# Seven block products for x@w_a and x@w_b, one pass for x2 from a single-precision g, and a new order of the first tiles

## The diff under test

Each pair j of feature blocks of w_a and w_b, but for the first two pairs of the first third, is computed from seven block products in place of eight (84 matmuls for 96), with the same banks, seeds and sums as the third stage. For this VectorE makes four sums of weight blocks for a pair (sum_ab) and four sums of blocks of x for a third (sum_x), and the weights are split in blocks of 512 columns in a ring of ten (low_ab). g is kept in single precision (pair_g), and its HI and LO are made in a ring of three while x2 is made in one pass over all eight banks. w_out is loaded into raw, in 12 pieces for a third. In the last phase of a third that has a successor, VectorE and ScalarE make the blocks of x for it. x is kept in single precision (xf) beside the seven split blocks. At the start tile 2 is scored before tile 0 is turned, the first weights are no longer copied by GpSimd, the loads stand in another order, and the units of the first two pairs run first over half 0 and then over half 1.

In make_pair, make(n, s, bank, first) is six matmuls. The edits, cut to their core:

```diff
+PLAIN = 2
+RING = 10
...
+AB_X = (XA11, XS3, XS2, XA12, XS1, XA22, XS4)
+AB_W = (B11, T3, T2, B21, T1, T4, B22)
...
-            g = sb(over, "g", [P, FA, 2, 2, N], F32R)
+            g = sb(over, "g", [P, FA, 2, N])
+            gs = sb(over, "gs", [P, 3, 2, 2, N], F32R)
...
+        UNIT_BANKS = ((0, 1), (6, 7), (0, 1), (6, 7), (4, 5), (6, 7), (4, 5), (6, 7))
...
             load_qk(0)
             load_qk(1)
+            load_qk(2)
             load_v(0)
-            load_qk(2)
             load_a(0)
             load_v(1)
+            load_b(0)
             load_v(2)
-            load_b(0)
-            for t in range(3, TILES):
+            load_qk(3)
+            load_v(3)
+            load_ab(1)
+            for t in (4, 5):
                 load_qk(t)
                 load_v(t)
-            load_ab(1)
...
+            def make_pair(T, j):
+                Q, before = set_ab(T, j), pair_no(T, j)
+                def make(n, s, bank, first):
+                    at = block_no(T, j, n)
+                    if s == 0:
+                        pe.wait_ge(ab_lo, at + 1)
+                        if j == (PLAIN if T == 0 else 0) and AB_X[n] in XB_ORDER[min(T, 1)]:
+                            pe.wait_ge(xb_lo, xb_count(T, AB_X[n]))
+                    for kt in range(2):
+                        last = product(ps[:, bank, 0:N],
+                                       lambda part: wab[:, at % RING, part, s * 256 + kt * P:s * 256 + (kt + 1) * P],
+                                       lambda part: x[:, AB_X[n], part, kt, :], first and kt == 0, kt == 1)
+                    last.then_inc(MADE[n], 1)
+                if before and j:
+                    pe.wait_ge(ab_a, 2 * before - 1)
+                elif T == 0:
+                    pe.wait_ge(a_saved, 3)
+                make(0, 0, BA[0], True)
+                if before and j:
+                    pe.wait_ge(g_set, 4 * before - 3)
+                elif T == 0:
+                    pe.wait_ge(g_plain, 3)
+                make(0, 1, BA[1], True)
+                make(1, 0, BE[0], True)
+                make(1, 1, BE[1], True)
+                for s in range(2):
+                    pe.wait_ge(b_seed, 2 * Q + s + 1)
+                    make(2, s, BB[s], False)
+                make(3, 0, BA[0], False)
+                make(3, 1, BA[1], False)
+                for s in range(2):
+                    pe.wait_ge(c_seed, 2 * Q + s + 1)
+                    make(4, s, BB[s], False)
+                make(5, 0, BC[0], False)
+                make(5, 1, BC[1], False)
+                for s in range(2):
+                    pe.wait_ge(c2_set, 4 * Q + s + 1)
+                    make(6, s, BB[s], False)
 
...
+                Q, pairs = set_e(T, 0), pair_no(T, NPAIR)
+                def step(f, bank):
+                    hf, col = int(bank in (2, 6)), int(bank >= 4)
+                    for d in range(2):
+                        at = col * 256 + d * P
+                        last = product(ps[:, bank + d, 0:N], lambda part: wo[:, f % 3, part, at:at + P],
+                                       lambda part: gs[:, f % 3, hf, part, :], f == 0, f == FA - 1)
+                    return last
+                for f in range(FA - 2):
+                    pe.wait_ge(wo_lo, FA * T + f + 1)
+                    pe.wait_ge(gs_lo, FA * T + f + 1)
+                    if f == 0:
+                        pe.wait_ge(ab_a, 2 * pairs - 1)
+                        pe.wait_ge(g_set, 4 * pairs - 3)
+                    step(f, 0)
+                    step(f, 2)
+                    if f == 0:
+                        pe.wait_ge(c2_set, 4 * Q)
+                    step(f, 4)
+                    if f == 0:
+                        pe.wait_ge(ab_a, 2 * pairs)
+                        pe.wait_ge(g_set, 4 * pairs)
+                    step(f, 6).then_inc(x2_step, 1)
+                pe.wait_ge(wo_lo, FA * (T + 1) - 1)
+                pe.wait_ge(gs_lo, FA * (T + 1) - 1)
+                step(FA - 2, 0)
+                step(FA - 2, 2)
+                pe.wait_ge(wo_lo, FA * (T + 1))
+                pe.wait_ge(gs_lo, FA * (T + 1))
+                step(FA - 1, 0).then_inc(x2_made, 1)
+                step(FA - 1, 2).then_inc(x2_made, 1)
+                step(FA - 2, 6)
+                step(FA - 2, 4)
+                step(FA - 1, 6).then_inc(x2_made, 1)
+                step(FA - 1, 4).then_inc(x2_made, 1)
...
+            def sum_ab(T, j, n):
+                base = 4 * pair_no(T, j)
+                if n == 0:
+                    dve.wait_ge(raw_in[j % 2], 16 * (3 * T + j // 2 + 1) + 16 * PH * T)
+                    dve.wait_ge(raw_b_in[j % 2], 16 * (3 * T + j // 2 + 1))
+                    if j:
+                        dve.wait_ge(ab_lo, block_no(T, j, 0))
+                    dve.tensor_tensor(tsum[:, 0], raw_block(j, 0, 1), raw_block(j, 0, 0), ALU.subtract).then_inc(ab_sum, 1)
+                elif n == 1:
+                    dve.wait_ge(ab_sum, base + 1)
+                    dve.tensor_tensor(tsum[:, 1], raw_block(j, 1, 1), tsum[:, 0], ALU.subtract).then_inc(ab_sum, 1)
+                elif n == 2:
+                    dve.tensor_tensor(raw_block(j, 0, 1), raw_block(j, 1, 1), raw_block(j, 0, 1),
+                                      ALU.subtract).then_inc(ab_sum, 1)
+                else:
+                    dve.wait_ge(ab_sum, base + 2)
+                    dve.tensor_tensor(tsum[:, 2], raw_block(j, 1, 0), tsum[:, 1], ALU.subtract).then_inc(ab_sum, 1)
+            def low_ab(T, j, n):
+                at = block_no(T, j, n)
+                kind = (B11, B21, T3, B22)[n] if T == 0 and j < PLAIN else AB_W[n]
+                src = {B11: raw_block(j, 0, 0), T3: raw_block(j, 0, 1), B21: raw_block(j, 1, 0),
+                       B22: raw_block(j, 1, 1), T1: tsum[:, 0], T2: tsum[:, 1], T4: tsum[:, 2]}[kind]
+                dve.wait_ge(ab_hi, at + 1)
+                rest(wab[:, at % RING, LO, :], src, wab[:, at % RING, HI, :]).then_inc(ab_lo, 1)
...
+            def pair_g(T, j, name):
+                Q, before = set_ab(T, j), pair_no(T, j)
+                if name == "C11":
+                    dve.wait_ge(ab_a, 2 * before + 1)
+                    dve.wait_ge(p2_made, 2 * Q + 2)
+                    dve.tensor_tensor(g[:, 2 * j, 0, :], ps[:, BA[1], 0:N], a_sb[:, 0, :], ALU.mult).then_inc(g_set, 1)
+                elif name == "C12":
+                    dve.wait_ge(ab_a, 2 * before + 2)
+                    dve.wait_ge(p3_made, 2 * Q + 2)
+                    dve.tensor_tensor(g[:, 2 * j + 1, 0, :], ps[:, BB[1], 0:N], a_sb[:, 1, :],
+                                      ALU.mult).then_inc(g_set, 1)
+                elif name == "C22":
+                    dve.wait_ge(c2_set, 4 * Q + 2)
+                    dve.tensor_tensor(g[:, 2 * j + 1, 1, :], c2[:, 0, 0, :], c2[:, 1, 0, :], ALU.mult).then_inc(g_set, 1)
+                else:
+                    dve.wait_ge(c2_set, 4 * Q + 4)
+                    dve.tensor_tensor(g[:, 2 * j, 1, :], c2[:, 0, 1, :], c2[:, 1, 1, :], ALU.mult).then_inc(g_set, 1)
+            def run_pair(T, j):
+                Q = set_ab(T, j)
+                ahead = j < NPAIR - 1
+                def next_ab(n):
+                    if ahead:
+                        low_ab(T, j + 1, n)
+                if ahead:
+                    for n in range(4):
+                        sum_ab(T, j + 1, n)
+                if T == 0 and j == PLAIN + 1:
+                    weigh()
+                next_ab(0)
+                next_ab(1)
+                next_ab(2)
+                next_ab(3)
+                if not ahead:
+                    low_wo(T, 0)
+                    low_g(T, 0)
+                    low_wo(T, 1)
+                    low_g(T, 1)
+                pair_g(T, j, "C11")
+                next_ab(4)
+                add_c(Q, "C22", 0)
+                add_c(Q, "C22", 1)
+                pair_g(T, j, "C22")
+                next_ab(5)
+                if not ahead:
+                    low_wo(T, 2)
+                    low_g(T, 2)
+                add_c(Q, "C21", 0)
+                add_c(Q, "C21", 1)
+                pair_g(T, j, "C21")
+                next_ab(6)
+                pair_g(T, j, "C12")
...
+                last = ahead and w == PH - 1
...
+                    if last:
+                        low_sum(T + 1, XA22)
+                        sum_x(T + 1, XS1)
+                        low_sum(T + 1, XA11)
+                        sum_x(T + 1, XS3)
+                        sum_x(T + 1, XS2)
+                        low_sum(T + 1, XA12)
+                        sum_x(T + 1, XS4)
+                    else:
+                        split_w2(T, w, 0)
+                        split_w2(T, w, 1)
+                add_c(Q, "C22", 0)
+                add_c(Q, "C22", 1)
+                if last:
                     split_w2(T, w, 0)
-                    split_w2(T, w, 1)
-                add_c(W, "C22", 0)
-                add_c(W, "C22", 1)
```

(179 more changed lines are left out.)

667 lines of the change are left out of this document (331 added, 336 removed).

## What the kernel has to compute

```python
x   = chunked_attention(q, k, v)      # (4, 8, 576, 64), chunks of 64; regrouped to 2304 x 512
x2  = ((x @ w_a) * (x @ w_b)) @ w_out # w_a, w_b: 512 x 1536, w_out: 1536 x 512
p   = probs / (probs.sum(-1, keepdims=True) + 1e-9)
out = 0
for e in range(4):                    # w1: 4 x 512 x 1024, w2: 4 x 1024 x 512
    out += p[:, e:e+1] * (relu(x2 @ w1[e]) @ w2[e])
```

## Where the time went without the edit

| what | value |
|---|---|
| time, median of 3 runs | 1274.81 us (1274.36 to 1276.22) |
| profiled execution: its time, its span | 1274.07 us, 1272.3 us |
| granted TensorE clock, mean | 0.995 |
| TensorE matmul busy | 1246.7 us, 98% of the span, 7734 instructions |
| VectorE busy | 698.1 us, 55% |
| ScalarE busy | 469.5 us, 37% |
| the chain that ended last | PE 93%, DVE 6%, ACT 1% |

### One profiled run, no edit

One profiled execution on the slowest core, in us unless ns is written; L12 is line 12 of the kernel. 1 busy time (PEld: TensorE's weight loads), 2 busy tenths in 40 slices (PEclk: granted clock), 3 DMA queues, 4 the chain that ended last, 5 costly groups with the idle time before them and its releaser, 6 DMA issues.

```text
span 1272.3 us, 18367 instructions
## 1 busy us (share of the span) xinstructions
PE 1246.7 (98%) x7734; PEld 1163.2 (91%) x7734; DVE 698.1 (55%) x1028; ACT 469.5 (37%) x795; POOL 2.8 (0%) x8
## 2 busy tenths in 40 slices
PE   7699999999999999999999999999999999999998
PEld 7699998888888899999888888889999988888887
DVE  4444248766666534424767766653342576666664
ACT  3333235444444313323444444432332343333332
POOL 0000000000000000000000000000000000000000
PEclk9899999999999999999999999999999999999999
DMA  7121122222221232112222222122211112211111
GB/s 251 34 84 66 45 70 70 84 90 92 92 91 67 75 108 83 67 50 90 72 77 76 84 92 92 67 83 100 83 67 56 60 66 67 67 67 66 67 34 50
DMA packets 27873, 98.73 MB, mean 78 GB/s; under 512 B 3216, under 2 KB 3216, under 8 KB 21648
## 3 DMA queue, kind: packets, MB, share of 16 engines
q1 hardware_dynamic: 27792, 97.57, 22.6%
HBM read 92.84 MB, written 4.72 MB: 77 GB/s over the span
## 4 chain that ended last, share of the span: by engine, by line
PE 93%; DVE 6%; ACT 1%; issue 0%
PE ps L290 30%; PE ps L292 30%; PE ps L291 30%; DVE h L874 3%; DVE c L869 1%; PE ps L318 1%; PE ps L307 1%; PE ps L299 1%; PE ps L326 1%; DVE c L866 1%; ACT prob_x L519 1%; DVE w L747 0%; DVE rowsum L773 0%; DVE rowmax L757 0%; DVE prob_x L779 0%
## 5 line engine op out<-in xcount | busy, mean ns | idle before, releaser
L290 PE MATMUL ps<-w,h 128*128 128x512 f32 x576 | 227.7, 395 | 5.9 <-DVE h L874 5.9
L292 PE MATMUL ps<-x,w 128*128 128x384 f32 x672 | 224.8, 335 | 0.0
L290 PE MATMUL ps<-x,w 128*128 128x384 f32 x672 | 224.7, 334 | 0.0
L291 PE MATMUL ps<-x,w 128*128 128x384 f32 x672 | 224.6, 334 | 0.0
L292 PE MATMUL ps<-w,h 128*128 128x512 f32 x576 | 224.5, 390 | 0.0
L291 PE MATMUL ps<-w,h 128*128 128x512 f32 x576 | 224.2, 389 | 0.0
L290 PE MATMUL ps<-x,wab 128*128 128x384 f32 x576 | 194.1, 337 | 8.6 <-DVE wab L747 8.6
L292 PE MATMUL ps<-x,wab 128*128 128x384 f32 x576 | 193.2, 335 | 0.0
L291 PE MATMUL ps<-x,wab 128*128 128x384 f32 x576 | 193.2, 335 | 0.0
L888 DVE SCALAR_TENSOR_TENSOR acc<-ps,pw,acc 128x512 f32<-128x512 f32 x126 | 94.5, 750 | 116.4 <-PE ps L292 116.4
L747 DVE TENSOR_TENSOR w<-raw,w 128x1024 fp32r<-128x1024 f32 x96 | 117.0, 1221 | 56.9 <-ACT w L510 56.9
(11 more groups left out here) (83 smaller groups left out, 1481.5 us busy)
## 6 DMA issues: line engine op xcount, KB each, us to landing
raw<-in_w SPq DMA_DIRECT2D x48, 1024.0 KB, 4.8
raw<-in_wab SPq DMA_DIRECT2D x36, 512.0 KB, 4.8
prob<-in_wo SPq DMA_DIRECT2D x36, 256.0 KB, 2.6
out<-acc SPq DMA_DIRECT2D x18, 256.0 KB, 2.0
q_sb<-in_q SPq DMA_DIRECT2D x14, 256.0 KB, 5.1
k_sb<-in_k SPq DMA_DIRECT2D x14, 256.0 KB, 5.3
v_sb<-in_v SPq DMA_DIRECT2D x14, 256.0 KB, 5.5
q_x<-in_q SPq DMA_DIRECT2D x4, 256.0 KB, 7.8
```

The source lines that it names most:

```text
L290: pe.matmul(dst, stat(HI), mov(HI), start=first, stop=False, skip_group_check=True)
L291: pe.matmul(dst, stat(HI), mov(LO), start=False, stop=False, skip_group_check=True)
L292: return pe.matmul(dst, stat(LO), mov(HI), start=False, stop=last, skip_group_check=True)
```

## Measured

| | before | after |
|---|---|---|
| time, median | 1274.59 us (1274.35 to 1276.22, 4 runs) | 1240.97 us (1240.66 to 1244.18, 4 runs) |
| span of the profiled execution | 1272.3 us | 1238.6 us |
| matmul instructions in the profile | 7734 | 7527 |
| VectorE busy | 698.1 us, 55% | 811.3 us, 66% |
| ScalarE busy | 469.5 us, 37% | 537.3 us, 43% |

What follows compares the result with a forecast made beforehand. The prediction took TensorE to bound the stage where the change acts. Its terms summed as -32.8 (pairs) + 5 (last phases) + 4 (x2 border) - 7 (start) = -31, so 1244 us, range 1235 to 1257 us.

Steps and rivals of the forecast that it cites:

- The term of the pairs: Pairs of feature columns: 84 matmuls in place of 96 in 16 pairs, 192 less at 0.171 us, 32.8 us gained.
- VectorE's load in a pair: Added sums, roundings, adds and products on VectorE in each pair: 12.1 us against 14.4 us of TensorE, little waiting expected.
- the strongest way to the other side: VectorE falls behind: 16 pairs wait 2.5 us or more, borders cost 5 us each, no start gain: 1280 us; chance of slower 0.04.
- The term of the last phases: Last phase of the first two thirds: eleven more VectorE operations, w2 halves behind the C22 adds: +5 us for two phases.
- The term of the x2 border: After x2 all four banks end together and S3, S2, A22 queue on VectorE: about 1.3 us, three times, +4 us.
- The term of the start: At the start, smaller blocks loaded before tiles 4 and 5 end most of the 8.6 us wait for wab: -7 us.

## Looking back

### Why the prediction was right, and where its terms were off

The change took the kernel from 1274.6 to 1241.0 us, 33.6 us less, where 1244 had been predicted. The main cause is the number of matmuls: 16 pairs of feature blocks need 84 matmuls each in place of 96, 192 less in all, at 0.173 us from one to the next, 33.3 us. With twelve matmuls put back into each of the 16 pairs the kernel took 1275.7 us, 34.7 more than without them. Beside this stand 6.7 us gained at the start and 6.1 us lost behind it, 4.4 in two waits and 1.7 mostly in one stretch at half clock. (The 2304 tokens are worked in three thirds. In each the pairs come first, then x2, then eight phases, 0 to 7, that make h and the output tiles; a rest is the low part of an operand, made by VectorE.)

- **The term of the pairs, 32.8 us, was right.** TensorE is bound there by its own pace: 117 matmuls in 20 us both before and after, while VectorE's busy time in the same window went from 7.85 to 16.82 us. The prediction took 20 us / 117 = 0.171 us; the timeline has 0.173.
- **VectorE's load in a pair was put too high, at 12.1 us of 14.4.** The kernel with seven more operations of 512 columns in 13 of the pairs took only 4.4 us more, and in it VectorE was busy without a break at 14.94 us a pair; less the seven at 0.60 us, that is 10.7 us. The durations in the rows (0.69 us at 512 columns, 0.56 at 384) overlap: the next operation starts after 0.60 and 0.47 us. So the share was 73% of the 14.56 us of a pair, and the strongest way to the other side, VectorE falling behind in the pairs, was further off than it looked. TensorE waited in no pair of the kernel after; with the seven operations added VectorE fell 0.4 us a pair behind, and TensorE's pairs still took only 0.14 and 0.05 us more in the last two thirds. The sum for that rival is also wrong by its own terms: 16 pairs at 2.5 us already give 1274.8 - 32.8 + 40 = 1282 us, and five borders at 5 us each make it 1307, not 1280.
- **The term of the last phases, +5 us, was right in cause and size.** The change puts two rests of w2 behind VectorE's C22 adds in phase 7 of two thirds. TensorE's wait ahead of the output tiles there went from 0.3 to 2.6 us, 4.5 us in all, and with both rests put back ahead of the adds it was 0.3 us again and the kernel took 1236.3 us, 4.7 less. The prediction blamed the added operations of 768 columns as well; those ahead of the adds had room, for VectorE stood idle 2.11 us between them and the adds.
- **The term of the x2 border, +4 us, was wrong: the border cost nothing.** The prediction said that all four bank pairs of x2 end together, with TensorE only two products ahead of the blocks of x2 that VectorE makes. In the code the last two steps are interleaved, so that the first bank pair is complete 30 matmuls (5.2 us) and the second 24 before the end of x2, and TensorE has the products with A11 and S3 behind that; the chain of x2 blocks fits. With these steps in plain order, 18 and 12 matmuls ahead, TensorE waited 5.3 us more at the three borders and the kernel took 1248.6 us, 7.6 more. The wait in phase 0 that both kernels have (0.8, 0.8 and 1.4 us in the three thirds) is not the border's: it came from a rest of w2 behind the adds, and with both rests of phase 0 moved ahead of them TensorE waited 2.8 us less and the median fell by another 3.3 us.
- **The term of the start, -7 us, was right in size, but it does not need the smaller blocks or the earlier loads that it rested on.** The marks in the chain give -6.7 us. The kernel before, with its blocks of 1024 columns and its loads as they were and only the split of the second pair of weights moved ahead of the softmax of tile 3 on ScalarE and VectorE, took 1266.6 us, 7.9 less. There the wait of 8.6 us was program order on two engines, and the low clock (0.74 from 40 to 60 us) went with it.
- **Not foreseen: the half clock behind a wait, about 1.5 us.** After the 2.6 us wait in the second third, TensorE's matmuls of 512 columns stand 0.43 us apart for some 3 us, and 0.23 us after that. This is most of the 1.7 us that the stretch up to the last third's phase 0 lost; with part of the wait filled by 24 short matmuls the clock stayed up and the stretch behind the wait was 1.44 us shorter. The timeline of the kernel after:

```profile
826.84 0.76 PE L328 MATMUL ps<-w,h 128*128 128x512 f32 x1 [2.57 <-DVE h L1176]
827.40 0.63 PE L329 MATMUL ps<-w,h 128*128 128x512 f32 x1
827.83 0.63 PE L330 MATMUL ps<-w,h 128*128 128x512 f32 x1
...
830.19 0.40 PE L330 MATMUL ps<-w,h 128*128 128x512 f32 x1
830.43 0.39 PE L328 MATMUL ps<-w,h 128*128 128x512 f32 x1
```

The two misses, a border term of +4 that was 0 in truth and a clock loss of 1.7 us that was not foreseen, pull the forecast opposite ways. They cancel in part, and the prediction lies 3 us above the measured time; that the sum came this near is to that extent luck. One thing is left open: that the order of the weight split gives the start's gain was shown on the kernel before; in the kernel after, where more was reordered, its parts (the score of tile 2, the loads, GpSimd's copies) were not tried one by one.

### What to carry to other kernels

Where one engine is busy for the whole of a stage, the gain from fewer instructions is their count times their distance, and what is left to judge is each border: list, for each, what the busy engine asks for next and how much of its own work lies ahead of it. Where a helper engine stands idle for an input, work whose own inputs are there should be put ahead of that wait in its program: here moving two rests in two of the phases gave 4.7 us, part of it by the clock, moving those of three more phases some 3 us, and one at the start 4.3 us, with nothing removed. Measure a helper's load by the distance of its instructions in a stretch where it never rests, not by their durations. And a helper that is a little over its share does not cost the overshoot at once: it falls behind, and what counts is how long the stage lasts against how far ahead it was.

### What the runs showed of the hardware

- The granted clock fell to half (1.2 GHz) behind a wait of 2.6 us of a TensorE that had been busy without a break, though not each time: in six of the eight such phases of four profiles (the kernel after, with matmuls put back, with doubled rests, with x2 in plain order), and 1.4 to 1.6 us were lost in each of three thirds with a fall that can be set against one without. It did not fall in the two phases where 24 short matmuls left 1.2 us of the wait idle, nor in the ten of five profiles whose wait was 0.3 us. The Trainium skill says in "TensorE: Matmul & The Clock Gate", section "What's actually happening", that activity is what releases the throttle; these runs agree.
- VectorE's two-input float32 operations, where nothing holds the next one up, overlap by 0.08 to 0.09 us: 0.60 us from start to start at 512 columns for a duration of 0.69, and 0.47 us at 384 for 0.55.
- TensorE's pace did not suffer from VectorE at full load beside it: 117 or 118 matmuls in 20 us, with VectorE busy for 19.8 to 19.9 of them.
